# Gated last layer of an attention + experts kernel: two pairs of banks, output two slices behind, block 0 split in the last expert pass

## The diff under test

PSUM banks 6 and 7, which only the windows used, become a second pair for gate and value: even slices use banks 0 and 1, odd ones 6 and 7, and TensorE waits for `act` of two slices back. The output works two slices behind, with three places for `act_hi` and `act_lo` (4096 bytes more of SBUF before `bT`). The output copies of a block follow slice 1 of the next. Block 0 is split in the last expert pass at f = 5, 6, 7, where other passes split the next tokens. A silu of one column is put behind the last pass's other work on ACT, ahead of the last copies of the sums; it needs a tile of 4 bytes, which takes 32. After block 5 the last two slices are put out tile by tile: both slices of tile 0, then of tile 1, and so on.

```diff
+    OUT_LAG = 2
...
+        silu_first = here("silu_first", [P, 1], F32)
...
-        pair_at = last_at + 8 * BN * 4 + BT * DM * 4
+        pair_at = last_at + 10 * BN * 4 + BT * DM * 4
...
-        act_hi = here("act_hi", [P, 2, BN], F32R)
-        act_lo = here("act_lo", [P, 2, BN], F32R)
+        act_hi = here("act_hi", [P, OUT_LAG + 1, BN], F32R)
+        act_lo = here("act_lo", [P, OUT_LAG + 1, BN], F32R)
...
+        def gates(f):
+
+            return (bank[0], bank[1]) if f % 2 == 0 else (bank[6], bank[7])
...
 (DVE, windows)
-                    if not last:
-                        if f in COPY_AT:
+                    if f in COPY_AT:
+                        if last:
+                            pair_lo(0, COPY_AT.index(f))
+                        else:
                             x_lo(j + 1, COPY_AT.index(f))
             y_copy(end)
...
 (DVE, last layer)
-                dve.tensor_tensor(act[:, par, :], silu[:, par, :], bank[1][:], ALU.mult).then_inc(act_made, 1)
+                dve.tensor_tensor(act[:, par, :], silu[:, par, :], gates(f)[1][:], ALU.mult).then_inc(act_made, 1)
...
-            dve.wait_ge(y_copied_act, (KC - 1) * (end + 1))
-            for c in range(KC):
-                pair_lo(0, c)
...
 (ACT)
+            def pair_hi(m, c):
+                if at_end(m, 0):
+
+                    act_e.wait_ge(y_copied_act, (KC - 1) * end)
+                    act_e.wait_ge(y_copied_dve, end)
+                if at_end(m, 1):
+                    act_e.wait_ge(y_copied_act, (KC - 1) * (end + 1))
+                    act_e.wait_ge(y_copied_dve, end + 1)
+                    act_e.wait_ge(f_split, FC2)
+                act_e.copy(block_of(m, 0, c), y_all[:, c, bass.ds(m * BN, BN)]).then_inc(b_hi, 1)
...
-                    if f in COPY_AT and not last:
-                        x_hi(j + 1, COPY_AT.index(f))
+                    if f in COPY_AT:
+                        if last:
+                            pair_hi(0, COPY_AT.index(f))
+                        else:
+                            x_hi(j + 1, COPY_AT.index(f))
                     if last and SPLIT_LAG <= f < SPLIT_LAG + EARLY:
                         hi_slice(f - SPLIT_LAG)
+            act_e.activation(silu_first[:], ident[:, 0:1], ACT.Silu)
             y_copies(end)
...
-            act_e.wait_ge(y_copied_dve, end + 1)
-            for c in range(KC):
-                pair_hi(0, c)
...
-                    if f == 0 and not at_end(m, 0):
+                    if f == OUT_LAG - 1 and not at_end(m, 0):
                         output(m - 1)
...
 (TensorE)
-                wait(pe, act_made, i)
+                wait(pe, act_made, i - 1)
...
-                        mm = three_passes(bank[n][:], hi[:, at], lo[:, at], block_of(m, 0, c), block_of(m, 1, c),
+                        mm = three_passes(gates(f)[n][:], hi[:, at], lo[:, at], block_of(m, 0, c), block_of(m, 1, c),
...
-                    if f:
-                        to_out(m, f - 1)
+                    if f >= OUT_LAG:
+                        to_out(m, f - OUT_LAG, range(BT))
                     elif not at_end(m, 0):
-                        to_out(m - 1, FC2 - 1)
-            to_out(NB - 1, FC2 - 1)
+                        to_out(m - 1, FC2 - OUT_LAG + f, range(BT))
+
+            for t in range(BT):
+                for f in range(FC2 - OUT_LAG, FC2):
+                    to_out(NB - 1, f, [t])
```

More of the change, by code:

```diff
@@ L90, in build @@
     NB = N // BN
-    assert DM % P == 0 and B == 4 and E == 8 and N % BN == 0 and FC2 % 2 == 0
+    OUT_LAG = 2
+    assert DM % P == 0 and B == 4 and E == 8 and N % BN == 0 and FC2 % (OUT_LAG + 1) == 0
     x_sorted = nc.dram_tensor("x_sorted", (E * REGION, ROW), F32)
@@ L839, in _, with pair_lo @@
                 x_lo(0, c)
+            def pair_lo(m, c):
+                dve.wait_ge(b_hi, KC * m + c + 1)
+                dve.tensor_tensor(block_of(m, 1, c), y_all[:, c, bass.ds(m * BN, BN)], block_of(m, 0, c).bitcast(F32),
+                                  ALU.subtract).then_inc(b_lo, 1)
             dve.wait_ge(tables_made, 1)
@@ L864, in act_steps @@
                 wait(dve, act_lo_made, i - 1)
-                dve.tensor_tensor(act[:, par, :], silu[:, par, :], bank[1][:], ALU.mult).then_inc(act_made, 1)
+                dve.tensor_tensor(act[:, par, :], silu[:, par, :], gates(f)[1][:], ALU.mult).then_inc(act_made, 1)
                 dve.wait_ge(act_hi_made, i + 1)
-                dve.tensor_tensor(act_lo[:, par, :], act[:, par, :], act_hi[:, par, :].bitcast(F32),
-                                  ALU.subtract).then_inc(act_lo_made, 1)
-            dve.wait_ge(y_copied_act, (KC - 1) * (end + 1))
-            for c in range(KC):
-                pair_lo(0, c)
+                dve.tensor_tensor(act_lo[:, f % (OUT_LAG + 1), :], act[:, par, :],
+                                  act_hi[:, f % (OUT_LAG + 1), :].bitcast(F32), ALU.subtract).then_inc(act_lo_made, 1)
             for m in rounds(dve, 0, NB - 1):
@@ L995, in silu_step @@
                 wait(act_e, act_made, i - 1)
-                act_e.activation(silu[:, par, :], bank[0][:], ACT.Silu).then_inc(silu_made, 1)
+                act_e.activation(silu[:, par, :], gates(f)[0][:], ACT.Silu).then_inc(silu_made, 1)
                 act_e.wait_ge(act_made, i + 1)
-                act_e.copy(act_hi[:, par, :], act[:, par, :]).then_inc(act_hi_made, 1)
+                act_e.copy(act_hi[:, f % (OUT_LAG + 1), :], act[:, par, :]).then_inc(act_hi_made, 1)
             def output(m):
@@ L1210, in gate_and_val, with to_out @@
                         at = slice((n * KC + c) * P, (n * KC + c + 1) * P)
-                        mm = three_passes(bank[n][:], hi[:, at], lo[:, at], block_of(m, 0, c), block_of(m, 1, c),
+                        mm = three_passes(gates(f)[n][:], hi[:, at], lo[:, at], block_of(m, 0, c), block_of(m, 1, c),
                                           c == 0, c == KC - 1)
                     mm.then_inc(gv_mm, 1)
-            def to_out(m, f):
+            def to_out(m, f, tiles):
                 i = m * FC2 + f
@@ L1219, in to_out @@
                 hi, lo = f_slice(f_hi_early, f_hi_late, f), f_slice(f_lo_early, f_lo_late, f)
-                for t in range(BT):
+                kept = f % (OUT_LAG + 1)
+                for t in tiles:
                     if f == 0:
@@ L1223, in to_out @@
                     ts = slice(t * P, (t + 1) * P)
-                    mm = three_passes(bank[2 + t][:, 0:DM], act_hi[:, f % 2, ts], act_lo[:, f % 2, ts],
+                    mm = three_passes(bank[2 + t][:, 0:DM], act_hi[:, kept, ts], act_lo[:, kept, ts],
                                       hi[:, at], lo[:, at], f == 0, f == FC2 - 1)
```

## What the kernel has to compute

```python
def _moe2_ref(x, w_gate, w_val, w_out):       # x: 3072 x 384
    g = x @ w_gate                            # 384 x 1536
    silu = g * (1.0 / (1.0 + np.exp(-g)))
    val = x @ w_val                           # 384 x 1536
    return (silu * val @ w_out).astype(np.float32)   # 1536 x 384
```

## Where the time went without the edit

| | us |
|---|---|
| median of three timed runs | 880.84 (879.64 to 881.88) |
| the profiled execution | 883.9, its span 881.7 |
| TensorE busy | 839.0 of the span |
| attention and routing | to about 190 |
| expert windows | about 190 to 419 |
| last layer, six blocks | about 419 to 871 |
| last stores | first at 872.69, end of span 881.7 |

### Its profile

One profiled execution on the slowest core, in us unless ns is written; L12 is line 12 of the kernel. 1 busy time (PEld: TensorE's weight loads), 2 busy tenths in 40 slices (PEclk: granted clock), 3 DMA queues, 4 the chain that ended last, 5 costly groups with the idle time before them and its releaser, 6 DMA issues.

```text
span 881.7 us, 16027 instructions
## 1 busy us (share of the span) xinstructions
PE 839.0 (95%) x6056; PEld 763.5 (87%) x6056; DVE 313.0 (35%) x601; ACT 285.9 (32%) x559; POOL 275.5 (31%) x209
## 2 busy tenths in 40 slices
PE   7977998789999999999899999999999999999995
PEld 6876888789999999999788888888888888888885
DVE  6988878632222222221322222322322231222221
ACT  1634444313444444443433212221221222122111
POOL 5857867204555555546242100010010001001001
PEclk9998999779999999999999999999999999999999
DMA  9955564155665467545120000000000000000000
GB/s 186 188 127 137 111 135 101 55 130 149 173 161 144 131 179 177 142 124 163 54 55 0 24 14 1 1 36 0 0 36 0 0 0 36 0 0 36 0 1 37
DMA packets 138889, 67.05 MB, mean 76 GB/s; under 512 B 86232, under 2 KB 136536, under 8 KB 138840
## 3 DMA queue, kind: packets, MB, share of 16 engines
q1 hardware_dynamic: 135768, 56.91, 26.9%
q0 software_dynamic: 3072, 9.45, 2.9%
HBM read 51.76 MB, written 14.59 MB: 75 GB/s over the span
## 4 chain that ended last, share of the span: by engine, by line
PE 86%; DVE 7%; issue 2%; DMA 2%; SPq 1%; another core or an unknown queue 0%; POOL 0%; ACT 0%; POOLq 0%; DVEq 0%
PE bank L1145 25%; PE bank L1147 25%; PE bank L1146 25%; PE bank L1120 2%; PE bank L1099 2%; PE bank L1089 2%; DMA xg<-x_sorted 1%; PE bank L1038 1%; PE bank L1057 1%; PE bank L1043 1%; DVE attn L646 1%; PE bank L1112 1%; PE bank L1154 1%; PE bank L1025 1%; DVE rT L638 1%
## 5 line engine op out<-in xcount | busy, mean ns | idle before, releaser
L531 POOL TENSOR_TENSOR w_lo<-raw,w_hi 128x768 fp32r<-128x768 f32 x64 | 117.9, 1842 | 118.0 <-ACT w_hi L897 118.0
L865 DVE TENSOR_TENSOR act<-silu,bank 128x512 f32<-128x512 f32 x72 | 49.5, 688 | 287.4 <-PE bank L1147 276.7
L584 POOL DMA_INDIRECT out_dram<-o_out,sorted_token x24 | 23.5, 980 | 380.1 <-ACT o_out L1004 374.6
L1146 PE MATMUL bank<-bT,f_hi_late 128*128 (+1 forms) x288 | 112.8, 392 | 0.0
L1147 PE MATMUL bank<-bT,f_lo_late 128*128 (+1 forms) x288 | 112.8, 392 | 0.0
L1145 PE MATMUL bank<-bT,f_hi_late 128*128 (+1 forms) x288 | 112.1, 389 | 0.0
L996 ACT ACTIVATE silu<-bank 128x512 f32<-128x512 f32 x72 | 43.1, 598 | 175.6 <-PE bank L1147 175.6
L998 ACT CAST act_hi<-act 128x512 fp32r<-128x512 f32 x72 | 44.7, 621 | 157.4 <-DVE act L865 157.4
L830 DVE SCALAR_TENSOR_TENSOR h_lo<-bank,h_hi 128x416 fp32r<-128x416 f32 x64 | 37.9, 592 | 149.8 <-ACT h_hi L955 149.8
L955 ACT ACTIVATE h_hi<-bank 128x416 fp32r<-128x416 f32 x64 | 33.2, 518 | 128.2 <-PE bank L1147 128.2
L1145 PE MATMUL bank<-h_hi,w_hi 128*128 128x416 f32 x192 | 69.2, 360 | 0.0
(11 more groups left out here) (168 smaller groups left out, 1642.4 us busy)
## 6 DMA issues: line engine op xcount, KB each, us to landing
raw<-in_moe_w_dram SPq DMA_DIRECT2D x128, 192.0 KB, 3.5
x_sorted<-zeros SPq DMA_DIRECT2D x8, 625.6 KB
xg<-x_sorted SPq DMA_DIRECT2D x8, 625.6 KB
k_in<-in_k_dram SPq DMA_DIRECT2D x24, 192.0 KB
r_in<-in_r_dram SPq DMA_DIRECT2D x24, 192.0 KB
v_in<-in_v_dram SPq DMA_DIRECT2D x24, 192.0 KB
raw<-in_moe_w_gate_dram SPq DMA_DIRECT2D x12, 192.0 KB, 2.6
raw<-in_moe_w_val_dram SPq DMA_DIRECT2D x12, 192.0 KB, 2.8
```

Of the source, the lines that this page charges most:

```text
L531: pool.tensor_tensor(w_lo[:, f, :], raw[:, f % RAW, 0:WC], w_hi[:, f, :].bitcast(F32), ALU.subtract).then_inc(w_split, 1)
L584: pool.indirect_dma_start(out[:, :], bass.IndirectOffsetOnAxis(sorted_token[:, m * BT + t:m * BT + t + 1].bitcast(U32), 0), o_out[:, t, :] ...
L865: dve.tensor_tensor(act[:, par, :], silu[:, par, :], bank[1][:], ALU.mult).then_inc(act_made, 1)
L1146: pe.matmul(ps, a_hi, b_lo_, start=False, stop=False)
```

## Timing with the edit

Change in run time: -0.68%.

The changed kernel takes 874.04 us in the median of four runs (872.37 to 874.63), the kernel before 880.92 in four (879.64 to 881.88). The ratio is 0.9932, with a 95% interval of 0.9915 to 0.9949: 6.0 us less by the ratio, 4.5 to 7.5 by its interval. Forecast were 875.2 and a gain of 5.6. The profiled execution took 874.45 us, its span 872.3.

What follows compares the result with a forecast made beforehand. TensorE, busy 95% of the span, was taken as the bound, so only its standing time, spacing and ends counted. Entry 2.5, banks 1.1 and tail 1.95 gave 5.6 us off the median 880.84: 875.2 us, range 872.8 to 878.8.

Steps and rivals of the forecast that it cites:

- Entry: Start of block 0: moving its split into the last expert pass removes TensorE's wait, 2.5 us back.
- they would meet the last 0.4 of POOL's: Last pass: two later DVE subtractions stand behind POOL's and move by some 0.4 us; TensorE loss taken as 0.
- The bound of 0.3 us loss: Block 0's entry: upper bound on TensorE's loss from DVE standing behind POOL in the last pass, 0.3 us.
- my worst case: Last pass: DVE stands for a whole POOL subtraction (2.68 us) each time, the last ending at 419.2 us.
- Table: ACT's table load (1.28 us) before block 0's first silu: already hidden, so moving it ahead is worth 0.
- Banks and lag: Slice 1 of block 0: with banks 6 and 7 TensorE no longer waits for slice 0's act, 1.1 us back.
- Tail: After block 5: one output round less before slice 11, so the first store moves 1.95 us forward.
- Rival B: Tail: the gain doesn't come back if landings rather than POOL's issue set the end; 877.2 us, chance 0.05.
- Spacing: TensorE's matmul steps after operands move in SBUF and banks: taken as 0, between 1.4 us gained and 2.9 lost.
- if the two slice times moved: Sign of a wrong prediction: early and late slices no longer take 4.18 and 4.12 us.
- The feared part: Spacing: the 48 late slices go as slowly as the early ones, 2.9 us lost.
- rival C: All matmuls from 190 us on: new places lengthen spacing by 1.5%, 9.9 us, so 885.1; chance 0.04, halfway 0.03.

Runs made afterwards that it cites:

- experiment 5: Changed kernel without the one-column silu, its tile kept; from last window matmul to end 456.88 us, one execution.
- the run by slice: Changed kernel with slice 10 put out for all four tiles, then slice 11, after block 5; last window matmul to end 458.44 us, median 873.75, ratio 0.9929.
- the one with 64 bytes: Changed kernel with late slices 128 bytes up and the block's tokens 64 bytes further still; last window matmul to end 456.7 us, one execution.
- experiment 9: Changed kernel unedited, timed again beside a padded kernel: 871.35 us in the median of six, ratio 0.9918 against the kernel before.
- experiment 8: Changed kernel with ACT casting the weight slice ahead of the block's part in the last pass; last window matmul to end 456.88 us, one execution.

## Afterwards

### Why the prediction was right

**Entry (2.5 forecast).** 2.69 became 0.19: 2.50, and the step behind the wait gave 0.08 more. Undoing the part alone gives 2.6 back. What it cost in the last pass was right in kind and size: two subtractions longer by 0.2 to 0.3 (I had said they would meet the last 0.4 of POOL's), no wait of TensorE. The bound of 0.3 us loss was not reached even with POOL always ahead; my worst case let the third subtraction stand too, and behind it there is no slice left to split.

**Table (0).** Shown by experiment 5: without the early silu the stretch is the same to 0.01.

**Banks and lag (1.1).** 1.34 became 0.23 (0.22 by the rounded rows): 1.11, and 0.08 in the step behind it. The reasoning was incomplete: with the lag of two there would have been two such waits, and the second pair takes both.

**Tail (1.95).** From the start of slice 11's last value matmul to the end it is 0.14 longer, and 2.11 of output no longer lies ahead of it: 1.97. The mechanism (tile 0's closing matmul, then POOL) holds to 0.01 us in the run by slice. Rival B is refuted by it: the end follows the first store, and 9.06 or 9.07 us lie between in all runs but the one with 64 bytes (9.22). How much of these 9 us the stores' issue and how much their landing sets is not shown; both begin with the first store.

**Spacing (0, between -1.4 and +2.9).** This is the term that was mis-sized, by 0.4 us of gain; by the prediction's own sign ("if the two slice times moved") it failed, though by less than any measurement of the time can see. The feared part didn't come: as all places keep their distances, early slices took 4.18 and the late ones behind a late output 4.12 as before, and rival C, slower by a new place, had no ground. But I priced spacing by place alone, from one early and one late slice that I called "the same in every block". Each block of the kernel before had others too: slice 3 took 4.20, slice 4 4.10 and slice 5 4.09. Spacing hangs on the order of work as well: with output two behind, one more late slice per block follows the output of an early one and takes 4.09.

With the step behind each wait counted to its wait, the parts are 2.58 + 1.19 + 1.97 + 0.38 = 6.1, the 6.1 of the stretch. What the timed medians show beyond that (6.9) is within their interval. The profiled runs differ by 9.4 in their spans, of which 3.3 lie before the last window matmul. They are there before the windows begin: their first matmul starts at 192.03 us before and at 188.38 after, where the change only moves tiles in SBUF. From 160 to 176 us the granted clock was 0.65 in the profile before and 0.89 in the one after; why, nothing here shows. Whether any of these 3.3 us belongs to the change is not shown; the timed medians leave it about 1 us (6.9, and 7.2 in experiment 9, against 6.1).

Whether the effect of 128 bytes comes from the layout of the SBUF or from how TensorE reads it stays open, and so does why the order matters for the steps after it.

### What to carry to other kernels

When an engine is busy through the whole of a layer (here 440.00 of 440.00 us), more banks and longer lags pay only where the stream starts and ends: look for the first slices, where nothing lies between two users of a bank, and for the first tile of the last store. Work that stands in front of a stage can go into the pass before it even where another engine makes it four times as long, if its reader is far enough away: in experiment 8 the last of it was still there 2.3 us before TensorE asked. Before trusting a matmul's step as a constant, compare the steps of operands at different offsets: a pad of 128 bytes was worth 1.1 us of the trace here, about as much as the wait at slice 1.

### What the runs showed of the hardware

- 18 matmuls of 512 columns with a weight load each take a time that depends on the distance in SBUF between weights and streamed operand: 4.08 to 4.13 us with a distance of 0 modulo 256, 4.13 with 64 (4.20 where no output lies between the slices), 4.17 to 4.20 with 128. Distances of 128 and 384 modulo 512 act alike, and in the windows 256 acts as 0.
- The 16-byte lines of the Trainium skill's page "SBUF — State Buffer", section "Door 1: The DMA port swizzle", do not explain this: all these distances are multiples of 16.
- The same 18 matmuls take 4.09 or 4.12 us depending on the output matmuls that ran before them.
- The step behind each wait of TensorE in block 0 was 0.30 to 0.31 us, where the stream steps by 0.23.
- A DVE subtraction with two inputs in SBUF that starts beside one of POOL's stands until that is through (2.77 against 0.69); with one input in a bank it does not (0.59, at 411.21 after the change).
- In four profiled executions whose times lie 2.1 us apart (the changed kernel twice, and experiments 5 and 8) the stretch from the last window matmul to the end was the same to 0.01 us: the trace resolves what timing can't.
